# The handover from the first item to the second in a sparse expert layer: splits and transposes under the first product, ReLU on two engines

### What is the reference?

```python
def reference(**kwargs):
    ...
    attn_out = _attn_ref(**attn_kwargs)                 # 4 batches, 12 heads, 448 x 64
    x = np.ascontiguousarray(attn_out.transpose(0, 2, 1, 3)).reshape(B * S, H * D)   # 1792 x 768
    x = _moe_ref(x=x, **moe_kwargs)                     # 8 experts, 768 -> 1024 -> 768, one expert per row
    return _moe2_ref(x=x, **moe2_kwargs)                # dense, 768 -> 2048 -> 768

def _moe_ref(x, expert_emb, tau, w1, w2):
    ...
    for e in range(E):
        mask = expert_idx == e
        h = np.maximum(x[mask] @ w1[e], 0.0)
        out[mask] = gate_w[mask, None] * (h @ w2[e])
```

### What was edited?

The rows' transposed copies `xT_hi` and `xT_lo` get a second buffer. The first iteration is taken out of the loop of TensorE, ScalarE and VectorE: TensorE transposes item 1's rows halfway through item 0's first product; ScalarE and VectorE split item 1's w1 chunks 0 to 4 ahead of item 0's ReLU in their order, each as its chunk is released; VectorE does the second half of item 0's ReLU. The last chunk's split stands between ReLU and the split of h. GpSimd's code is the same (it subtracts chunks 1 and 4 of item 1).

```diff
+        xT_hi, xT_lo = ([a, sb(f"{name}1", [P, C1, P], F32R)] for a, name in ((xT_hi, "xT_hi"), (xT_lo, "xT_lo")))
...
-                        pe.matmul(out, xT_hi[:, c, :], w1_hi[:, c, some], start=c == 0, stop=False)
+                        pe.matmul(out, xT_hi[n % 2][:, c, :], w1_hi[:, c, some], start=c == 0, stop=False)
...
# TensorE
-            for n in range(items):
+            product1(0, 0, C1 // 2)
+            transpose_x(1, 1)
+            product1(0, C1 // 2, C1)
+            transpose_h(0, 0)
+            for n in range(1, items):
                 body(n, n % 2)
...
# ScalarE
             def x_hi(n):
                 act.wait_ge(s_xt, n + 1)
-                if n > 0:
-                    act.wait_ge(s_1, n * C1)
+                if n > 1:
+                    act.wait_ge(s_1, (n - 1) * C1)
...
             x_hi(0)
-            for n in range(items):
+            for c in range(2):
+                hi1(1, c)
+            x_hi(1)
+            for c in range(2, C1 - 1):
+                hi1(1, c)
+            relu(0, 0)
+            hi1(1, C1 - 1)
+            h_hi(0, 0)
+            for n in range(1, items):
                 body(n, n % 2)
...
# VectorE
+            def relu_first():
+
+                dve.wait_ge(s_1, C1)
+                dve.tensor_scalar(h_sb[:, H1:F], ps_h[:, 1, 0:H1], 0.0, None, ALU.max).then_inc(s_relu, 1)
...
-            for n in range(items):
+            lo1(1, 0)
+            x_lo(1)
+            for c in range(1, C1 - 1):
+                lo1(1, c)
+            relu_first()
+            lo1(1, C1 - 1)
+            h_lo(0, 0)
+            for n in range(1, items):
                 body(n, n % 2)
```

More of the change, by code:

```diff
@@ L824, in product1 @@
                         out = ps_h[:, half, 0:H1]
-                        pe.matmul(out, xT_hi[:, c, :], w1_hi[:, c, some], start=c == 0, stop=False)
-                        pe.matmul(out, xT_hi[:, c, :], w1_lo[:, c, some], start=False, stop=False)
-                        last = pe.matmul(out, xT_lo[:, c, :], w1_hi[:, c, some], start=False, stop=c == C1 - 1)
+                        pe.matmul(out, xT_hi[n % 2][:, c, :], w1_hi[:, c, some], start=c == 0, stop=False)
+                        pe.matmul(out, xT_hi[n % 2][:, c, :], w1_lo[:, c, some], start=False, stop=False)
+                        last = pe.matmul(out, xT_lo[n % 2][:, c, :], w1_hi[:, c, some], start=False, stop=c == C1 - 1)
                     last.then_inc(s_1, 1)
@@ L919, in x_hi @@
                 act.wait_ge(s_xt, n + 1)
-                if n > 0:
-                    act.wait_ge(s_1, n * C1)
-                out = xT_hi[:, :, :].rearrange("p (b c) r -> p b (c r)", b=2)
+                if n > 1:
+                    act.wait_ge(s_1, (n - 1) * C1)
+                out = xT_hi[n % 2][:, :, :].rearrange("p (b c) r -> p b (c r)", b=2)
                 act.copy(out, ps_x[:, :, 0:3 * P]).then_inc(s_xhi, 1)
@@ L953, in in_high @@
                 act.wait_ge(s_in_in[0], 16)
-                act.copy(xT_hi[:, :, :], in_raw[0][:, :, :]).then_inc(s_in0, 1)
+                act.copy(xT_hi[0][:, :, :], in_raw[0][:, :, :]).then_inc(s_in0, 1)
             def body(n, u):
@@ L1115, in x_lo @@
                 dve.wait_ge(s_xhi, n + 1)
-                out = xT_lo[:, :, :].rearrange("p (b c) r -> p b (c r)", b=2)
-                high = xT_hi[:, :, :].bitcast(F32).rearrange("p (b c) r -> p b (c r)", b=2)
+                out = xT_lo[n % 2][:, :, :].rearrange("p (b c) r -> p b (c r)", b=2)
+                high = xT_hi[n % 2][:, :, :].bitcast(F32).rearrange("p (b c) r -> p b (c r)", b=2)
                 dve.tensor_tensor(out, ps_x[:, :, 0:3 * P], high, ALU.subtract).then_inc(s_xlo, 1)
+            def relu_first():
+                dve.wait_ge(s_1, C1)
+                dve.tensor_scalar(h_sb[:, H1:F], ps_h[:, 1, 0:H1], 0.0, None, ALU.max).then_inc(s_relu, 1)
             def h_lo(n, u):
@@ L1144, in in_low @@
                 dve.wait_ge(s_in0, 1)
-                dve.tensor_tensor(xT_lo[:, :, :], in_raw[0][:, :, :], xT_hi[:, :, :].bitcast(F32), ALU.subtract)
+                dve.tensor_tensor(xT_lo[0][:, :, :], in_raw[0][:, :, :], xT_hi[0][:, :, :].bitcast(F32), ALU.subtract)
             choice()
```

### What does the profiler show before the change?

The page is one execution under the profiler, slowest core; times in us unless marked ns, Lnnn a source line. Parts: engine busy times, 40 slices in busy tenths (PEclk is TensorE's granted clock), DMA queues, the critical chain, the costliest instruction groups (busy, mean ns, idle before and its releaser), DMA issues. The chain is left out here.

```text
span 1237.5 us, 21285 instructions
## 1 busy us (share of the span) xinstructions
PE 1186.6 (96%) x7086; PEld 1070.5 (87%) x7086; DVE 883.6 (71%) x1125; ACT 745.2 (60%) x1387; POOL 593.9 (48%) x639
## 2 busy tenths in 40 slices
PE   4999999999779999999999999999999999999997
PEld 3888888888558999999999988999999999999987
DVE  4999999999668999999999995455442245552222
ACT  4999999999646877787787763333331222221222
POOL 7898888888266667767766752222000010000010
PEclk9999999999969999999999999999999999999999
DMA  2244333321113644664364143433544321113343
GB/s 68 61 134 118 104 102 109 87 76 46 31 39 128 243 154 154 230 256 154 137 247 154 40 137 104 118 104 102 166 127 129 107 99 51 52 52 102 102 154 103
DMA packets 101755, 144.76 MB, mean 117 GB/s; under 512 B 32136, under 2 KB 72840, under 8 KB 101648
## 3 DMA queue, kind: packets, MB, share of 16 engines
q1 hardware_dynamic: 96048, 115.72, 30.1%
q0 software_dynamic: 5600, 27.68, 6.8%
HBM read 205.83 MB, written 19.34 MB: 182 GB/s over the span
## 5 line engine op out<-in xcount | busy, mean ns | idle before, releaser
L910 ACT CAST w_hi<-w_raw 128x768 fp32r<-128x768 f32 (+1 forms) x294 | 249.3, 930 | 17.2 <-DMA w_raw<-moe_w_in 11.7
L1104 DVE TENSOR_TENSOR w_lo<-w_raw,w_hi 128x1024 fp32r<-128x1024 f32 x82 | 181.4, 2248 | 1.4 <-ACT w_hi L910 1.3
L750 POOL TENSOR_TENSOR w_lo<-w_raw,w_hi 128x1024 fp32r<-128x1024 f32 x44 | 112.0, 2550 | 97.6 <-ACT w_hi L910 97.6
L1112 DVE TENSOR_TENSOR w_lo<-w_raw,w_hi 128x768 fp32r<-128x768 f32 x126 | 138.5, 1162 | 0.0
L1454 ACT ACTIVATE small_h<-ps_f 128x448 f32<-128x448 f32 x64 | 34.9, 546 | 163.6 <-PE ps_f L1324 163.6
L403 ACT ACTIVATE probs<-ps_s,neg_max 112x448 f32<-112x448 f32 x192 | 123.0, 651 | 0.2 <-DVE neg_max L458 0.2
L1542 DVE TENSOR_TENSOR g_sb<-ps_f,small_h 128x448 f32<-128x448 f32 x64 | 40.0, 625 | 112.6 <-ACT small_h L1454 112.6
L458 DVE TENSOR_REDUCE neg_max<-ps_s 112x2 f32<-112x896 f32 x96 | 104.3, 1086 | 22.4 <-PE ps_s L286 22.4
L1420 POOL DMA_INDIRECT out_rows<-y_sb,out_index x9 | 9.4, 1046 | 229.0 <-ACT o_sb L1479 178.6
L855 PE MATMUL ps_y<-w_hi,hT_hi 128*128 128x384 f32 x336 | 116.7, 347 | 1.2 <-issue 1.2
L757 POOL TENSOR_TENSOR w_lo<-w_raw,w_hi 128x768 fp32r<-128x768 f32 x42 | 107.1, 2555 | 21.9 <-ACT w_hi L910 19.0
(11 more groups left out here) (232 smaller groups left out, 3344.3 us busy)
## 6 DMA issues: line engine op xcount, KB each, us to landing
w_raw<-moe_w_in SPq DMA_DIRECT2D x80, 1536.0 KB
out_raw<-moe_w_out_in SPq DMA_DIRECT2D x64, 384.0 KB, 3.1
in_raw<-moe_w_in_in SPq DMA_DIRECT2D x32, 384.0 KB, 4.2
qk_raw<-q_in SPq DMA_DIRECT2D x48, 112.0 KB, 2.1
qk_raw<-k_in SPq DMA_DIRECT2D x48, 112.0 KB, 2.2
v_raw<-v_in SPq DMA_DIRECT2D x48, 112.0 KB, 2.0
x_rows<-x_tok SPq DMA_DIRECT2D x48, 112.0 KB, 2.6
w_raw<-moe_w_in SPq DMA_DIRECT2D x6, 512.0 KB, 3.8
```

What stands on the lines that cost most here:

```text
L750: pool.tensor_tensor(w1_lo[:, c, :], w1_raw[:, c, :], w1_hi[:, c, :].bitcast(F32), ALU.subtract).then_inc(s_w1plo, 1)
L910: act.copy(out[:, c, :], raw[:, c, :]).then_inc(s_hi, 1)
L1104: dve.tensor_tensor(w1_lo[:, c, :], w1_raw[:, c, :], w1_hi[:, c, :].bitcast(F32), ALU.subtract).then_inc(s_w1lo, 1)
L1112: dve.tensor_tensor(w2_lo[:, c, :], w2_raw[:, c, :], w2_hi[:, c, :].bitcast(F32), ALU.subtract).then_inc(s_w2lo, 1)
```

### How fast was the old version?

| | before |
|---|---|
| time, median of 3 | 1237.57 us |
| profiled execution: its time | 1239.49 us |
| profiled execution: its span | 1237.5 us |
| TensorE busy | 1186.6 us (96%) |
| VectorE busy | 883.6 us (71%) |
| ScalarE busy | 745.2 us (60%) |
| GpSimd busy | 593.9 us (48%) |
| mean granted TensorE clock | 0.987 |
| first products: matmuls of `ps_h`, first and last start | 355.88 to about 725 us |

### Did it help?

| | before | after |
|---|---|---|
| time, median of 20 runs | 1237.94 us (1236.12 to 1239.49) | 1236.0 us (1234.53 to 1237.28) |
| profiled execution, its time | 1239.49 us | 1235.45 us |
| profiled execution, its span | 1237.5 us | 1233.6 us |
| mean granted TensorE clock | 0.987 | 0.989 |

The time lies in the stated range, but 2.5 us above the value forecast and within 0.2% of before, an outcome that had been given a chance of 0.20.

A forecast was written before the change was run, and what follows sets the result against it. TensorE was taken to bound the kernel where the change acts, running gapless through the experts from 381.46 us. The terms 1.9 - 0.4 + 1.2 + 1.6 = 4.3 us won gave 1233.5 us, range 1231.8 to 1236.6.

The forecast's parts named there:

- Item 1's first product: TensorE, item 1: product starts at about 368.7 us without a wait and ends at 377.1, 4.3 us won.
- Both waits for low parts of the weights: TensorE, item 1: 1.89 us idle before the first product and 1.21 us within it, counted as 1.9 and 1.2 won.
- the earlier start: Start of item 1's first product: 1.9 us won from the idle wait, less 0.4 us for later transposes of h.
- The lower clock after the 1.89 us stretch: TensorE, item 1's first product: lower clock after idling cost 1.6 us, to be won unless the 1 us gap still lowers it.
- VectorE's half of ReLU: Item 0's ReLU: stands behind a subtraction placed at 365.8 to 367.0 us, done at 367.7; transposes of h start 0.4 later.
- The danger: VectorE, chunk 3's subtraction held by GpSimd's: ReLU ends near 371 us; with a second hold, product near 383, time 1239 us.
- The step that failed: Experts after 381.46 us: TensorE runs without a gap, so time won before that should reach the end.
- a lower clock, 1.6 us: TensorE, item 1's first product: if the 1 us gap still lowers the clock, 1.6 us of the gain goes.
- the 8.4 us allowed: Item 1's first product: the second half's 18 matmuls took 4.2 us, so 36 want 8.4 us.

### Why was the prediction right on the handover and too large in its sum?

The main cause of the measured outcome: the change won about 4.5 us between items 0 and 1, and its second buffer gave back 2.3 us over the rest of the expert stage. Some 1.9 us of that arises because TensorE's matmuls that take their stationary operand from the second buffer need 233 ns each instead of 227, and what sets this is the place at which the buffer lies; the rest stands in the second products, and its cause is open. With the second buffer used by item 1 alone the kernel took 1233.2 us, a ratio of 0.9958 to before, where the change has 0.9983. With only the second buffer added to the kernel before, nothing reordered, it took 1240.7 us, a ratio of 1.0015. And with 192 bytes of padding per partition ahead of the buffer and 64 behind it, the full change took 1233.4 us against 1237.5 us, a ratio of 0.9962. Moved by 192 bytes in its turn, the single buffer of the kernel before made every first product 8.40 us long instead of 8.19, a ratio of 1.0039.

Point by point:

- Item 1's first product was to start without a wait at about 368.7 us and to end at 377.1 us, instead of 381.46. It started at 368.50 and ended at 376.99. Both waits for low parts of the weights (1.89 and 1.21 us) were gone. The terms of the gain were 1.75 us for the earlier start (1.5 forecast), 1.21 us (1.2) and 1.51 us for the clock (1.6): 4.47 us where 4.3 were forecast.
- The lower clock after the 1.89 us stretch was to be saved. It was: the first matmul took 0.48 us, not 0.77, and the granted clock from 362 to 382 us was 1.00, where it had been 0.94 and 0.89. TensorE's idle stretch ahead of that product was now 0.79 us, before the transposes of h, and the clock stayed at 2.4 GHz behind it. The Trainium skill, on its page "TensorE: Matmul & The Clock Gate" (What's actually happening), says that the array's clock is halved or full by how busy the array has been of late. The trace agrees on the two levels: the granted clock of before was 0.50, 1.2 GHz, from 370.3 to 373.0 us, behind the 1.89 us without work, and 1.00 again in the loop.
- VectorE's half of ReLU was to be done at 367.7 us, behind a subtraction, and the transposes to start 0.4 us later than before. VectorE's half began at 366.90 us, at the same time as ScalarE's, and took 0.69 us against 0.60; the transposes started at 367.65 us, 0.38 us later than the 367.27 of before. One reading behind this was off, without harm to the sum: in the kernel before, item 0's product ended at 365.93 us, where the row transposes of item 1 began, and not at about 366.7 us, where these ended. Two halves on ScalarE would have ended at 366.90 + 1.09 = 367.99 us instead of 367.59, so dividing them is worth some 0.4 us here; that is worked out and was not run alone.
- The danger was a VectorE subtraction held by GpSimd's. It came at VectorE's next subtraction, where it was free: 1.78 us instead of 1.2, ending 1.08 us after GpSimd's. In the kernel before, the one of 2.68 us ended 1.09 us after GpSimd's. The Trainium skill, on its page "SBUF — State Buffer" (SBUF: two separate sides), says that the two engines share a pair of ports that one operation holds for its whole length when VectorE's has two inputs in SBUF and GpSimd's reads there. The trace agrees: each delayed subtraction's end stands about one subtraction (1.2 us) behind GpSimd's end, and VectorE's half of ReLU, whose input is in PSUM, took its 0.69 us while GpSimd's was under way.
- The step that failed is the one that the forecast began with: that time won before 381.46 us should reach the end, as TensorE runs through the experts without a gap. It does run without a gap, before and after. But the work of the engine that bounds the kernel had become dearer: the loop from the end of item 1's first product to that of item 19 took 328.50 us instead of 326.16, with no idle time in either. The sum had no term for what the second buffer does to the other items, and priced all matmuls at what the old buffer gave. That the time still lies in the stated range, up to 1236.6 us, is luck: the forecast named a lower clock, 1.6 us, as what could take from the gain, and the clock held.
- Item 1 itself pays too: its 36 matmuls took 8.49 us against the 8.4 us allowed. With the padded buffer they took 8.30 us.

One more point belongs to the size. The two profiled executions differ by 4.0 us, which looks like the forecast come true; but the one of before was 1.55 us above its median, and 1.77 us of the difference stand in the last stretch, where nothing was changed. Only the medians, and the loop beside the handover, tell 1.9 us.

What stays open: why the place matters. In seven places the price rose with the distance of the stationary operand's start from w1's, modulo 1024 bytes: 227 ns at 0, 229 at 64, 232 to 233 at 128 and 192. w1 was never moved, so whether it is the distance from the moving operand or the stationary operand's own position is not shown. Chunks that lie 512 bytes further on in the stationary operand cost the same, so the pattern repeats after 512 bytes at the latest; whether sooner, no run shows. All kernels also have slower and faster halves of the second products (24 matmuls in 4.24 to 4.34 us), which changed between kernels with the same layout. There the change lost 0.64 us over the loop, the second buffer alone 0.68 us, the second buffer used by item 1 alone 0.11 us and the padded one 0.04 us; the cause was not tried by itself.

### What carries over to other kernels?

When a buffer is added to a kernel whose bound engine has no idle time, look beyond the stretch that was changed: compare the period of an item, and the distance between starts of two like matmuls, before and after. In this kernel the second buffer cost nearly 3% of each matmul that reads it, in every item that used it, while its gain came once; a shift by 192 bytes gave that back, and a buffer used only by the item that needs it did too. And set the profiled execution's time beside the median before subtracting one span from another.

### What did the runs show of the hardware that was not expected?

- The same matmul (128 rows, 512 columns moving, float32r) took 227 ns or 233 ns, start to start, at the full granted clock and with no idle time, only by where its stationary operand lay in SBUF. Moving the kernel's single buffer by 192 bytes made the kernel slower (1242.9 against 1237.5 us, ratio 1.0039). The Trainium skill's page "TensorE: Matmul & The Clock Gate" (Back-to-back issue gap) gives N/2.4 + 2.5 ns for an isolated matmul at the full clock, 215.8 ns for 512 columns, an estimate from its formula; in these runs, with a weight load for every matmul, it was 227 ns at best, and the measurement decides.
- The price does not depend on the chunk (512 bytes further on in the stationary operand, 4096 in the moving one): with the single buffer moved, all groups of three matmuls of a product took 0.70 us on average, and at the old place, from the fourth group on, 0.68 us.
- How long TensorE stays at the lower clock at the start of the expert stage changes between executions whose instructions up to there are the same. The first matmuls were 0.43 us apart, start to start, until 359.6 us in the trace of the change, until 361.2 us with the second buffer used by item 1 alone and until 358.2 us with the padded buffer. The first 18 matmuls took 5.9, 7.1 and 5.9 us: more than 1 us between executions that no change explains.
